# Attention, experts and feed-forward in one kernel: the first three units of the phase chain taken together, its buffers doubled, one slot order from chunk 0 on

## The diff under test

1. `a_in`, `main`, `log_sq`, `eps_mag` and `flip` are used in two pairs by `pair(u)`: units 0 and 1 share pair 0, unit 2 has pair 1, and so on in turn. `squares(u)` waits only for the turns of the unit that had the pair before (`freed(u)`), and the waits of ACT for DVE and POOL inside the chain are gone.
2. Units 0, 1 and 2 go through the chain together ahead of the slots. Four PSUM banks stand in for the one bank of the sums meanwhile (`cum_of`).
3. Every slot from 0 on has the order that slots had from 3 on; `summed(n)` is always chunk n + 3.
4. `leading(0)`, `leading(1)` stand in slots 20 and 21, `first_trailing(0)`, `(1)` in slots 21 and 22.
5. `load(0)` waits for `s_fill` at 32, which is the clearing of the spare rows and of region 0's tail; the other seven tails are waited for behind it.
6. `sorted_slots` stands directly behind `route_vector`, and POOL waits for it before it splits weights.

```diff
+    main = [sb(ctx, f"main{i}", [P, 2 * W]) for i in range(2)]
...
-        if n in (1, 2):
-            return [2 * n, 2 * n + 1]
-        return [n + 3] if 3 <= n < NCH - 3 else []
+        return [n + 3] if 0 <= n < NCH - 3 else []
...
-        return {(0, 1): u_bank, (1, 0): sc_bank}.get((m, part), cum_bank)
+        return {(0, 1): kt_bank, (1, 0): sc_bank, (1, 1): qt_bank, (2, 0): u_bank}.get((m, part), cum_bank)
+    def pair(u):
+        return 0 if u < 2 else (u - 1) % 2
+    def freed(u):
+        return u - 1 if u >= 3 else 0
...
         load_a(0)
         load_a(1)
+        load_a(2)
         load_chunk(0)
         load_chunk(1)
+        load_a(3)
...
         def squares(u):
-            need(act, s_turn, u if u >= 2 else 0)
+            need(act, s_turn, freed(u))
-            if u >= 2:
-                act.wait_ge(s_cap, u)
-                act.wait_ge(s_dif, u)
...
         logs(0)
         logs(1)
+        squares(2)
+        logs(2)
         for u in range(2):
             epsilon(u)
             cosine_tanh(u)
+        epsilon(2)
         falls(0)
         falls(1)
+        cosine_tanh(2)
         act.preload_act_table_set("trig_and_small")
-        angle(0)
-        angle(1)
-        squares(2)
+        for u in range(3):
+            angle(u)
...
-                if n == NCH - 2:
+                if n == NCH - 4:
                     leading(0)
-                if n == NCH - 1:
+                if n == NCH - 3:
                     leading(1)
...
             if n == NCH:
-                first_trailing(0)
-                first_trailing(1)
                 pick_experts(GLAST)
+            if n in (NCH - 3, NCH - 2):
+                first_trailing(n - NCH + 3)
...
-            sp.dma_start(xs[bass.ds(row, P), :], zeros[:, :]).then_inc(s_tail, 16)
-        sp.wait_ge(s_fill, 16)
+            sp.dma_start(xs[bass.ds(row, P), :], zeros[:, :]).then_inc(s_tail if e else s_fill, 16)
-        sp.wait_ge(s_tail, 16 * E)
+        sp.wait_ge(s_fill, 32)
         load(0)
+        sp.wait_ge(s_tail, 16 * (E - 1))
...
         pool.wait_ge(s_table, 1)
+        pool.wait_ge(s_slots, 1)
...
         route_vector(dve, block_tokens)
+        sorted_slots(dve)
```

## What the kernel has to compute

```python
def _attn_ref(q, k, v, a_re, a_im):            # (4, 8, 768, 48) each
    mag = np.sqrt(a_re * a_re + a_im * a_im)
    scale = np.minimum(mag, 0.999) / (mag + 1e-06)
    a_re_n, a_im_n = (a_re * scale, a_im * scale)
    for t in range(S):
        ar, ai = (a_re_n[:, :, t, :, None], a_im_n[:, :, t, :, None])
        new_re = ar * S_re - ai * S_im
        new_im = ar * S_im + ai * S_re
        kv = np.einsum('bhd,bhe->bhde', k[:, :, t], v[:, :, t])
        S_re, S_im = (new_re + kv, new_im)
        y[:, :, t] = np.einsum('bhd,bhde->bhe', q[:, :, t], S_re)
    return y
...
    # then, on x = y as (3072, 384):
    e_idx = np.argmax(x @ w_gate, axis=1)      # one of 8 experts for each token
    for e in range(E):
        h = np.maximum(x[mask] @ w1[e], 0.0)   # 384 -> 1024
        out[mask] = gate_w[mask, None] * eom[mask, e, None] * (h @ w2[e])
...
    h = x @ w_in                               # 384 -> 2048
    return np.maximum(0.01 * h, h) @ w_out
```

## The kernel as it stood

| | |
|---|---|
| median of 3 runs | 1078.72 us (1077.73 to 1079.5) |
| the profiled execution | 1079.13 us, its span 1076.7 us |
| busy in the span | PE 972.0, PEld 854.3, POOL 512.9, ACT 463.6, DVE 429.9 us |
| chunk 0, 1, 2, 3 written to `x_ring` at | 58.16, 85.17, 103.93, 116.37 us |
| the last chunk (23) written at | 342.43 us |
| the first expert block's layer 1 begins at | 367.10 us |

### Its profile

The page is one execution under the profiler, slowest core; times in us unless marked ns, Lnnn a source line. Parts: engine busy times, 40 slices in busy tenths (PEclk is TensorE's granted clock), DMA queues, the critical chain, the costliest instruction groups (busy, mean ns, idle before and its releaser), DMA issues.

```text
span 1076.7 us, 17364 instructions
## 1 busy us (share of the span) xinstructions
PE 972.0 (90%) x5836; PEld 854.3 (79%) x5837; DVE 429.9 (40%) x742; ACT 463.6 (43%) x776; POOL 512.9 (48%) x429
## 2 busy tenths in 40 slices
PE   2878988888886389999999999999999999999996
PEld 0656777777776279999989898989999999999995
DVE  4663878888866343233232333111211211111110
ACT  7664887887764122222222223333333333333322
POOL 2221556465535357568683994334242243433433
PEclk9955999999998699999999999999999999999998
DMA  6221236433003443344244452001010010100000
GB/s 199 89 81 23 75 90 212 131 94 98 30 30 109 152 147 97 100 161 144 92 121 155 158 175 56 15 15 37 16 37 16 15 37 15 37 1 1 30 1 30
DMA packets 47190, 84.04 MB, mean 78 GB/s; under 512 B 23812, under 2 KB 36376, under 8 KB 44568
## 3 DMA queue, kind: packets, MB, share of 16 engines
q1 hardware_dynamic: 40984, 48.59, 14.9%
q0 software_dynamic: 6144, 34.65, 9.1%
HBM read 65.80 MB, written 17.38 MB: 77 GB/s over the span
## 4 chain that ended last, share of the span: by engine, by line
PE 74%; ACT 7%; DVE 6%; issue 5%; POOL 5%; DMA 1%; SPq 1%; POOLq 0%; DVEq 0%; ACTq 0%
PE bank L2163 19%; PE bank L2176 18%; PE bank L2143 10%; PE bank L2121 9%; POOL wm L1905 3%; PE bank L1162 2%; PE bank L2131 2%; PE bank L1141 2%; PE bank L1175 2%; PE bank L1149 2%; PE bank L1177 1%; PE bank L1217 1%; PE bank L1230 1%; PE bank L1203 1%; POOL wm L1903 1%
## 5 line engine op out<-in xcount | busy, mean ns | idle before, releaser
L1932 POOL TENSOR_TENSOR act_r<-act_f,act_r 128x512 fp32r<-128x512 f32 x96 | 124.4, 1296 | 260.4 <-ACT act_r L1991 257.8
L2176 PE MATMUL bank<-w_out_r,act_r 128*128 128x384 f32 x1152 | 217.6, 337 | 0.3 <-POOL act_r L1932 0.3
L2163 PE MATMUL bank<-x,w_in_r 128*128 128x512 f32 x864 | 216.7, 395 | 0.0
L2176 PEld LDWEIGHTS bank<-w_out_r,act_r 128*128 128x128 f32 x1152 | 204.8, 188 | 8.9 <-POOL act_r L1932 0.6
L2052 DVE TENSOR_TENSOR act_f<-bank,small 128x512 f32<-128x512 f32 x96 | 66.4, 692 | 292.7 <-ACT small L1988 275.3
L2163 PEld LDWEIGHTS bank<-x,w_in_r 128*128 128x128 f32 x864 | 159.6, 188 | 29.5
L1988 ACT ACTIVATE small<-bank 128x512 f32<-128x512 f32 x96 | 57.4, 598 | 191.5 <-PE bank L2163 191.4
L2143 PE MATMUL bank<-wm,h_tr 128*128 (+1 forms) x696 | 130.2, 342 | 4.5 <-DVE h_tr L2036 4.5
L2121 PE MATMUL bank<-wm,x_tr 128*128 (+1 forms) x522 | 128.2, 399 | 3.9 <-POOL wm L1905 1.7
L2143 PEld LDWEIGHTS bank<-wm,h_tr 128*128 128x128 f32 x696 | 121.6, 190 | 5.1 <-issue 5.0
L2121 PEld LDWEIGHTS bank<-wm,x_tr 128*128 128x128 f32 x522 | 97.0, 190 | 24.5 <-issue 5.0
(11 more groups left out here) (195 smaller groups left out, 1419.5 us busy)
## 6 DMA issues: line engine op xcount, KB each, us to landing
stage<-moe_w POOLq DMA_DIRECT2D x12, 1536.0 KB, 7.0
qkv_in<-in_qkv SPq DMA_DIRECT2D x24, 576.0 KB, 6.0
a_in<-in_a SPq DMA_DIRECT2D x11, 768.0 KB, 5.0
stage<-moe_w SPq DMA_DIRECT2D x4, 1536.0 KB, 7.7
x_b<-x_sorted SPq DMA_DIRECT2D x30, 193.0 KB
y_sorted<-y_b SPq DMA_DIRECT2D x29, 192.0 KB
xg<-y_sorted SPq DMA_DIRECT2D x24, 192.0 KB, 2.4
stage<-w_out POOLq DMA_DIRECT2D x2, 1536.0 KB, 7.0
```

The source lines that it names most:

```text
L1932: pool.tensor_tensor(a[:, 1, :], act_f[f % 2][:, :], a[:, 0, :].bitcast(F32), ALU.subtract).then_inc(s_gl, 1)
L2163: last = pe.matmul(h_bank[f % 2][:, :], w_in_r[:, wp, t * F2 + f * P:t * F2 + (f + 1) * P], window_part(w, xp)[:, t, :], start=(t == 0 and ...
L2176: last = pe.matmul(o_bank[j][:, 0:W], a[:, ap, j * P:(j + 1) * P], w_out_r[:, wp, f * W:(f + 1) * W], start=(f == 0 and n == 0), stop=(f = ...
```

## Timing with the edit

The edit saved 3.5% of the run time.

| | before | after |
|---|---|---|
| median | 1079.11 us, 4 runs (1077.73 to 1080.25) | 1039.73 us, 4 runs (1038.34 to 1046.87) |
| ratio, with its 95% interval | | 0.965 (0.9612 to 0.9689) |
| the profiled execution, its span | 1079.13, 1076.7 | 1046.87, 1044.9 |
| busy PE, ACT, DVE, POOL | 972.0, 463.6, 429.9, 512.9 | 954.9, 459.1, 423.3, 515.1 |
| scores of chunk 4 / layer 1 of the fifth block begin at | 112.28 / 409.73 | 89.16 / 377.64 |

The forecast was 1044 with a range of 1034 to 1058. The changed kernel is 3.5% faster, but its times lie further apart than those of before: in a second measurement it gave 1037.98 to 1048.83, median 1041.98. The profiled execution shown here is one of the long ones; why is the first thing that the traces have to tell.

The account below looks back on a forecast made before the run. PE was taken to bound the kernel from 400 us on, with gains before that. Early slots 26.3 + weights 0 + first load 2.9 + sorted slots 5.6 = 34.8 off 1079.13 gave 1044.3, called 1044, range 1034 to 1058.

Parts of the forecast that it names:

- What bounds the kernel: PE has no gap worth naming from 400 us on; only an earlier start counts there, other gains lie before.
- the three places named: Start of attention, gap between attention and experts, and a stall in the second expert block.
- the squares' wait: Slots 4 to 19: ending ACT's 1.28 idle per odd slot gains nothing; up to 10 if the cover were missing.
- The start: Ahead of slot 0: units 0 to 2 together make the first scores start at 33 instead of 30.9, costing 2.1.
- Slot 0 at the low clock: First attention slot: runs at the low clock, 17 us nearly gapless on PE, scores of chunk 1 at 50.
- Slots 1 to 3 at 12.0: Early attention: high clock, 12.0 us per slot, ending at 86 instead of 112.28; gain 26.3, including the start's 2.1 loss.
- Weights of expert 0: Slots 20 to 22: copies lose 3.0, subtractions moved from before the last choice of experts win 3.1; sum 0, within 3.
- The first load: Between attention and experts: load needs only the first tail, goes out at 358.8 instead of 361.74; 2.9 won, at worst nothing.
- Sorted slots: Expert blocks: scan moved away from POOL's subtraction, layer 1 to layer 1 falls from 15.14 to 9.52; 5.6 won.
- rival 1: Clock falls again in slots 1 to 3 or does not rise in slot 0: 1049 to 1059; chance 0.23.
- rival 2: More than forecast: ACT's 1.28 tells, or clock rises inside slot 0; 3 to 11 better, 1033 to 1041; chance 0.14.
- Rivals 3, 4 and 5: 3: joint start only changes waits, 1059 to 1075, 0.05; 4: clock stays 0.50, slower; 5: change ineffective; 4 and 5, 0.03.

Follow-up runs that it names:

- the kernel before with the late parts alone: Kernel before, plus only expert 0's weights taken apart in slots 20 to 22, first load behind one clearing, sorted slots early: median 1071.63 us against 1078.59.

## Review

### Why the prediction was right

The time came out within 5 us of the forecast (1039.73 against 1044, and 1041.98 in the second measurement), and the places of the gain were the right ones, but the closeness is in part luck: terms that were wrong cancelled. In the profile after the forecast 26.3 + 0 + 8.5 was 23.1 + 1.9 + 7.1. Both signs by which the prediction was to be known as wrong came: the windows of slots 1 to 3 show stretches at 0.50, and the period of two slots fell from 24.0 to 23.5.

- **What bounds the kernel**: right. The gain lies in the three places named, except for what the squares' wait gave in the steady slots.
- **The start, 2.1 lost**: 3.2 in this profile (34.10 against 30.9 for the first scores), 0.9 to 4.3 in the twelve profiles with the joint start (0.9 to 1.8 in the five with extra matmuls ahead of slot 0). The chain of steps came as listed, each some tenths later. One sum in it is off by little: two squares of 0.84 and two logarithms of 0.94 make 3.6 end to end, not 3.4.
- **Slot 0 at the low clock, 17 us**: 15.4 here, and the scores of chunk 1 came at 49.52 against a forecast 50. But it was no fixed figure: 12.3 to 16.1 in the same code, 11.7 with PE kept busy ahead of it. And the picture of a slot that runs at the low clock throughout was wrong: the clock changed within it.
- **Slots 1 to 3 at 12.0**: two errors that cancelled. At the high clock they take 11.1, in part since the wait of the squares is gone (with the wait put back, and extra matmuls, 11.9 to 12.0, which is the 12.0 taken from the earlier trace rows). And in three of the six profiled executions of these slots they were not at the high clock all along. Chunk 4's scores came at 79.1 to 89.2; 86 lies between.
- **The squares' wait, 0**: the step that failed. It is worth 6 to 7.5. The step said that PE's outputs were held by the sum of turns and that ACT's delay found cover there; but PE was idle for 0.22 in front of the scores of chunk 14, which the row doesn't show. That was the sign that there was no cover left: the idle time goes with the wait and comes back with it. The prediction had named up to 10 as the price if the cover were missing, and kept it in its range.
- **Weights of expert 0, 0 within 3**: about 1 won, mainly from 2.4 lost, 3.3 won at the end and 0.8 at the first load. The 0.3 that was to be left over from the subtractions doesn't follow from its numbers (6.63 less 2.9 and 2.2 is 1.5), yet they cost nothing that shows in slot 22, which takes 9.2 (9.1 before).
- **The first load, 2.9 won**: about 0.3. The load does go out 2.4 earlier behind the ends than before; from the ends to the load it takes 13.0 before, 11.9 with the weights moved and the old wait, 11.4 with the new wait and the weights at their old places, and 10.7 with both. The 1.0 by which the first layer 1 starts earlier is mostly lost at the second block. The lower bound of that term, nothing won, was nearest.
- **Sorted slots, 5.6**: 5.6 by the ruler.
- **The rivals**: rival 1 (low clock in slots 1 to 3) happened in part in the profiled execution, 1046.87; rival 2 (ACT's 1.28 tells after all, the clock rises inside slot 0) came too, its first half in every profile of the changed kernel. They were treated as alternatives and came both at once, in one kernel from one run to the next. Rivals 3, 4 and 5 did not come.

Of the 39 us in all, the late parts brought 7, the squares' wait 6 to 7.5, and the joint start with one slot order the rest, some 25. No run was made for that largest term, but two that were made differ in it: the kernel before with the late parts alone (1071.63) and the changed kernel with the squares' wait put back (1049.31) are 22.3 apart, and chunk 4's scores come at 111.96 and 86.65. How much of it is the start and how much the slot order stays open, since the two were never taken apart.

What stays open: stretches of 3 to 10 us at 0.50 come in the steady slots too, one to three in a profile, in kernels with extra matmuls as well. Most cost 1.2 to 3.3, two of them nothing that shows. They don't come just anywhere: of the 24 in the fourteen profiles, 21 begin in slot 5, 9, 13 or 17, and in these PE is idle longest (2.44 of 12.23 in slot 13 of the profile after, against 0.64, 1.82 and 0.12 in the three slots behind it). That PE's idle time brings them is thus likely but not shown; extra matmuls in these slots were not tried.

### What to carry to other kernels

A small idle time in front of the bounding engine (0.22 us here) can mean that the chain behind it is on the path: a wait upstream of it may then have a price, and a run with and without that wait is the way to learn it. Where an engine idles a little in each step of a start-up phase, its clock can be worth more than its waits; idle slots filled with unused matmuls gave 5 us here and took away most of the spread. Where a transfer is brought forward, ask what its first user then costs, since here 1.0 of an earlier start became at most 0.3 at the second block.

### What the runs showed of the hardware

- One DVE subtraction of 128x3072 with both inputs in SBUF (3.35 us) stretches what POOL does beside it: a tensor operation from 0.20 to 3.28, a scatter's issue from 0.96 or 1.09 to 3.44 and 4.02. Where the tally waited behind it, it cost 1.5 on the path.
- The same code ran 1037.98 to 1048.83, mostly because the clock of PE in slots 0 to 3 was high at other times (these slots took 45.6 to 55.1 in six profiles); with unused matmuls in PE's waits it ran 1033.39 to 1035.52. An fp32 matmul of 128 columns on `ident` took 0.12 per instruction at the high clock (24 instructions for 12 of them in 2.84).
- The first layer 1 takes 6.93 in the profile after, where PE did nothing for 13 us ahead of its transposes, and 4.32 behind extra matmuls.
- The stretches at the low clock in the steady slots begin in slot 5, 9, 13 or 17 in 21 of 24 cases, the slots in which PE is idle longest (2.44 of 12.23).
